# One-core recurrence and two expert layers: list products on GpSimd, joined scan instructions, early maxima

## What was changed

- Scan: both halves of a chunk pass through the four tanh first (the gate of the input now lands in its final buffer, and no longer waits for VectorE to have used the half before); then come one exponential for each channel group over the whole chunk, one square and the root. The last chunk keeps its halves. VectorE forms the gated input of a half in one instruction instead of two.
- Maxima: the row maxima and the minimum over the first nine chunks are taken between the last copies of the scan; what is left afterwards covers the last chunk alone.
- List stage: the product with the tile numbers is made by GpSimd, on a semaphore of its own.
- Between the layers TensorE gets 46 idle products in place of 32.

```diff
--- before.py
+++ after.py
@@ -203,7 +203,6 @@
         q_sb = parts["q"].rearrange("p (b h c) -> p b h c", b=2, h=HB)
         gx_sb = parts["gx"].rearrange("p (b h c) -> p b h c", b=2, h=HB)
         h_sb = parts["h"].rearrange("p (h c) -> p h c", h=HB)
-        th_i = parts["th"].rearrange("p (b c) -> p b c", b=2)
         assert NS % 2 == 0
         rows_w = [w2room[:, 0:CHUNK * HB * RW],
                   w1room[:, 0:CHUNK * HB * RW]]
@@ -341,6 +340,7 @@
             sem("refused_made"), sem("refused_turned"), sem("found_made"), sem("found_summed"))
         size_counted, size_summed, lows_made, lows_pooled = (
             sem("size_counted"), sem("size_summed"), sem("lows_made"), sem("lows_pooled"))
+        tile_named = sem("tile_named")
         emb_rooted, yout_zeroed = sem("emb_rooted"), sem("yout_zeroed")
         redo_step, redo_begun = sem("redo_step"), sem("redo_begun")
         inexact_set = sem("inexact_set")
@@ -563,6 +563,12 @@
             pool.memset(en_wide, 0.0).then_inc(en_cleared, 1)
             store_rows(NS - 1, 1, tiles_of[-1])
 
+            for c, (t0, n) in enumerate(PICKS):
+                pool.wait_ge(hi_made, c + 1)
+                pool.tensor_tensor(named[c % 2][:, 0, :, :, :], ohhi[c % 2],
+                                   tile_b[:, t0:t0 + PICK].rearrange("p (q t) -> p q t", t=2).unsqueeze(2)
+                                   .to_broadcast([P, PICK // 2, T1, 2]), ALU.mult).then_inc(tile_named, 1)
+
             def gather(g, par):
                 if not (isinstance(g, int) and g < 2):
                     pool.wait_ge(xT_ready[0], g - 1)
@@ -695,14 +701,18 @@
                 act.wait_ge(r_T, u + HB)
                 act.activation(decay, banks[:, 0:2, 0:w], ACT.Tanh, scale=0.5).then_inc(r_free, HB)
                 act.wait_ge(i_T, u + HB)
-                act.wait_ge(x_free, u + HB)
-                act.activation(th_i[:, :, 0:w], banks[:, 2:4, 0:w], ACT.Tanh, scale=0.5).then_inc(i_free, HB)
-                act.wait_ge(r_free, u + 2 * HB)
+                act.activation(gx_sb[:, par, :, c0:c0 + w], banks[:, 2:4, 0:w], ACT.Tanh, scale=0.5).then_inc(i_free, HB)
+
+            def decays(s, par, c0, w, units):
+                act.wait_ge(r_free, units)
                 for hf in range(HB):
-                    act.activation(decay[:, hf, :], decay[:, hf, :], ACT.Exp,
-                                   bias=ap_sb[:, 4, hf:hf + 1], scale=ap_sb[:, 4, hf:hf + 1]).then_inc(decay_done, 1)
-                act.wait_ge(decay_done, u + HB)
-                act.activation(q_sb[:, par, :, c0:c0 + w], decay, ACT.Square).then_inc(square_done, 1)
+                    decay = a_sb[:, par, hf, c0:c0 + w]
+                    act.activation(decay, decay, ACT.Exp, bias=ap_sb[:, 4, hf:hf + 1], scale=ap_sb[:, 4, hf:hf + 1]
+                                   ).then_inc(decay_done, 1)
+
+            def squares(par, c0, w, decays):
+                act.wait_ge(decay_done, decays)
+                act.activation(q_sb[:, par, :, c0:c0 + w], a_sb[:, par, :, c0:c0 + w], ACT.Square).then_inc(square_done, 1)
 
             def root(par, c0, w, squares):
                 act.wait_ge(square_done, squares)
@@ -712,13 +722,19 @@
             def stage(s, par, tiles):
                 if not (isinstance(s, int) and s == 0):
                     act.wait_ge(scan_done, 2 * s)
-                for j, n in loads(tiles):
-                    half(s, par, j, n)
                 if isinstance(s, int) and s == NS - 1:
                     for j, n in loads(tiles):
-                        root(par, j * LW, n * P, CHUNK // LOAD * s + j + 1)
+                        half(s, par, j, n)
+                        decays(s, par, j * LW, n * P, units_before(s) + (j + 2) * HB)
+                        squares(par, j * LW, n * P, HB * (s + j + 1))
+                    for j, n in loads(tiles):
+                        root(par, j * LW, n * P, s + j + 1)
                 else:
-                    root(par, 0, CW, CHUNK // LOAD * (s + 1))
+                    for j, n in loads(tiles):
+                        half(s, par, j, n)
+                    decays(s, par, 0, CW, units_before(s + 1) + HB)
+                    squares(par, 0, CW, HB * (s + 1))
+                    root(par, 0, CW, s + 1)
 
             chunks(act, stage)
             act.wait_ge(act_step, 3)
@@ -1119,7 +1135,8 @@
             keep_busy(20, 3)
 
             for c, (t0, n) in enumerate(PICKS):
-                pe.wait_ge(pick_in, 2 * (c + 1))
+                pe.wait_ge(pick_in, c + 1)
+                pe.wait_ge(tile_named, c + 1)
                 pe.wait_ge(low_named, c + 1)
                 for t in range(n):
                     mm = pe.matmul(bank(6)[:, 0:2 * T1].rearrange("p (k r) -> p k r", k=2), ohlo[c % 2][:, t // 2, :, t % 2],
@@ -1233,7 +1250,7 @@
             experts(pe, 0, expert1)
             keep_busy(5)
             ranks(BL1 + 1)
-            keep_busy(32)
+            keep_busy(46)
             turn_x(1, 0, xrow)
             pe.wait_ge(plan_made, 1)
 
@@ -1337,15 +1354,15 @@
 
             later_constants()
 
-            def gate(s, par, j, n, hf):
+            def gate(s, par, j, n):
 
                 u = units_before(s) + j * HB
                 c0, w = j * LW, n * P
                 dve.wait_ge(i_free, u + 2 * HB)
-                dve.wait_ge(x_T, u + hf + 1)
-                dve.scalar_tensor_tensor(out=gx_sb[:, par, hf, c0:c0 + w], in0=th_i[:, hf, 0:w], scalar=1.0,
-                                         in1=bank(4 + hf)[:, 0:w], op0=ALU.add, op1=ALU.mult
-                                         ).then_inc(x_free, 1)
+                dve.wait_ge(x_T, u + HB)
+                dve.scalar_tensor_tensor(out=gx_sb[:, par, :, c0:c0 + w], in0=gx_sb[:, par, :, c0:c0 + w], scalar=1.0,
+                                         in1=ps.rearrange("p (b c) -> p b c", c=512)[:, 4:6, 0:w], op0=ALU.add,
+                                         op1=ALU.mult).then_inc(x_free, HB)
 
             def scan_input(s, par, tiles):
                 w = tiles * P
@@ -1395,14 +1412,12 @@
                 if earlier:
                     scan_input(s - 1, 1 - par, CHUNK)
                     scan_half(s - 1, 1 - par, CHUNK, 0)
-                for hf in range(HB):
-                    gate(s, par, j0, n0, hf)
+                gate(s, par, j0, n0)
                 if earlier:
                     copy_rows(s - 1, 1 - par, CHUNK, 0, 1)
                     scan_half(s - 1, 1 - par, CHUNK, 1)
                     copy_rows(s - 1, 1 - par, CHUNK, 1, 3)
-                for hf in range(HB):
-                    gate(s, par, j1, n1, hf)
+                gate(s, par, j1, n1)
                 if earlier:
                     copy_rows(s - 1, 1 - par, CHUNK, 3, GROUPS)
                     logits(s - 1, 1 - par, CHUNK)
@@ -1444,7 +1459,14 @@
             dve.wait_ge(act_step, 4)
             step(dve.tensor_scalar(embs[:, 2:3], embs[:, 1:2], 1e-6, None, ALU.add))
             dve.reciprocal(embs[:, 3:4], embs[:, 2:3]).then_inc(emb_rooted, 1)
-            last_copies(2, len(LAST_GROUPS))
+            EARLIER = CHUNK * (NS - 1)
+            last_copies(2, 3)
+            dve.wait_ge(scan_done, 2 * NS + 4)
+            dve.wait_ge(logits_made, NS - 1)
+            step.later(dve.tensor_reduce(vmax[:, 0:EARLIER], L[:, 0:EARLIER, :], AX.X, ALU.max))
+            last_copies(3, 4)
+            step.later(dve.tensor_reduce(low, L[:, 0:EARLIER, :].rearrange("p t e -> p (t e)"), AX.X, ALU.min))
+            last_copies(4, len(LAST_GROUPS))
             dve.wait_ge(row_copied, GROUPS * (NS - 1) + len(LAST_GROUPS) + 2)
             dve.tensor_tensor(L[:, CHUNK * (NS - 1):NT, :], rowbuf[1][:, 0:LAST_TILES, 0, 0:E],
                               rowbuf[1][:, 0:LAST_TILES, 1, P:RW], ALU.add).then_inc(logits_made, 1)
@@ -1464,13 +1486,13 @@
                 step(dve.memset(closed_f, 0.0))
 
             real = L[:, 0:NT, :]
-            step.later(dve.tensor_reduce(vmax[:, 0:NT], real, AX.X, ALU.max))
-            step.later(dve.tensor_reduce(low, Lf, AX.X, ALU.min))
+            step.later(dve.tensor_reduce(vmax[:, EARLIER:NT], real[:, EARLIER:NT, :], AX.X, ALU.max))
+            step.later(dve.tensor_reduce(scale, L[:, EARLIER:NTP, :].rearrange("p t e -> p (t e)"), AX.X, ALU.min))
             if NTP > NT:
                 step.later(dve.memset(vmax[:, NT:NTP], BIG))
             step.sync()
             step(dve.tensor_reduce(top, vmax[:, 0:NT], AX.X, ALU.max))
-            step(dve.tensor_scalar(low, low, -1.0, None, ALU.mult))
+            step(dve.tensor_scalar(low, low, scale, -1.0, ALU.min, ALU.mult))
             dve.tensor_tensor(span, top, low, ALU.max).then_inc(span_made, 1)
             step.later(dve.tensor_scalar(bias2_first, steps13[:, :], -QUARTERS[0], 0.5, ALU.mult, ALU.add))
             step(dve.tensor_scalar(cand2_first, steps2[:, :], QUARTERS[0], None, ALU.mult))
@@ -1740,9 +1762,6 @@
```

(3 more changed lines are left out.)

## The computation

```
sig_r, sig_i = sigmoid(r_gate), sigmoid(i_gate)
a_t     = exp(8 * sig_r * log(clip(sigmoid(a_param))))      # decay
norm    = sqrt(max(1 - a_t * a_t, 1e-6))
x_gated = norm * sig_i * x
h = a_t[:, t] * h + x_gated[:, t]                           # over 5056 steps, per sequence
...
# layer 1: 8 logits a row; (row, expert) pairs in falling order of logit are assigned
#          while the expert has room (cap = N // 8); every row goes to one expert
out[mask] = relu(x[mask] @ w1[e]) @ w2[e]
...
# layer 2: expert = argmax of the normalised dots with 8 embeddings; output scaled by its softmax
out[mask] = gate_w[mask, None] * (relu(x[mask] @ w1[e]) @ w2[e])
```

## The kernel as it stood

| what | before |
|---|---|
| median of 3 runs | 1299.06 us (1298.47 to 1301.54) |
| the profiled execution's own time | 1299.91 us |
| its span in the profile | 1298.1 us |
| busy over the span: TensorE, VectorE, ScalarE, GpSimd | 92%, 58%, 54%, 29% |
| scan, 100 to 120 us: busy ScalarE, VectorE, TensorE | 19.81, 18.93, 15.73 of 20 us |
| same stretch: share of the DMA engines, GB/s | 0.93, 330 |
| list stage, 260 to 270 us: busy VectorE, ScalarE, TensorE | 9.80, 4.89, 6.26 of 10 us |
| between the layers, 785 to 790 us: TensorE busy, granted clock | 1.46 of 5 us, 1.00 |
| first products of layer 2, 790 to 795 us: TensorE busy, granted clock | 3.77 of 5 us, 0.68 |

### One profiled run, no edit

The page is one execution under the profiler, slowest core; times in us unless marked ns, Lnnn a source line. Parts: engine busy times, 40 slices in busy tenths (PEclk is TensorE's granted clock), DMA queues, the critical chain, the costliest instruction groups (busy, mean ns, idle before and its releaser), DMA issues.

```text
span 1298.1 us, 27137 instructions
## 1 busy us (share of the span) xinstructions
PE 1193.3 (92%) x9013; PEld 1102.9 (85%) x9015; DVE 757.6 (58%) x1912; ACT 701.9 (54%) x1199; POOL 375.3 (29%) x523
## 2 busy tenths in 40 slices
PE   3877667789999999999999998999999999999997
PEld 3766633269999999999999996899999999999996
DVE  4899877766665666566666665453444535334332
ACT  6999654236666767576666673243443434334332
POOL 0000000035444454444544421322322222223222
PEclk8999889899999999999999999999999999999999
DMA  6798453022222222222313107231222313111111
GB/s 238 248 319 308 171 191 99 32 82 70 75 78 76 74 79 73 80 74 74 105 51 106 49 26 204 85 104 45 77 88 90 109 47 109 44 41 41 45 45 40
DMA packets 59436, 129.62 MB, mean 100 GB/s; under 512 B 7782, under 2 KB 34671, under 8 KB 59344
## 3 DMA queue, kind: packets, MB, share of 16 engines
q1 hardware_dynamic: 40128, 75.13, 17.4%
q0 software_dynamic: 18224, 53.02, 12.7%
q10 hardware_dynamic: 992, 0.28, 0.1%
HBM read 95.14 MB, written 35.10 MB: 100 GB/s over the span
## 4 chain that ended last, share of the span: by engine, by line
PE 80%; DVE 9%; issue 5%; ACT 2%; DMA 1%; SPq 1%; DVEq 0%; POOL 0%; ACTq 0%; POOLq 0%
PE ps L1155 12%; PE ps L1159 12%; PE ps L1156 12%; PE ps L1194 12%; PE ps L1179 6%; PE ps L1180 6%; PE ps L1178 6%; PE ps L1193 5%; PE ps L1141 3%; PE ps L1021 2%; DVE arena L1346 1%; PE ps L931 1%; PE ps L1197 1%; PE ps L947 1%; PE ps L939 1%
## 5 line engine op out<-in xcount | busy, mean ns | idle before, releaser
L1155 PE MATMUL ps<-xTh,w1h 128*128 128x256 f32 x1312 | 375.4, 286 | 4.7 <-issue 2.8
L1159 PE MATMUL ps<-xTl,w1h 128*128 128x256 f32 x1312 | 371.9, 283 | 0.2 <-DVE xTl L1759 0.2
L1156 PE MATMUL ps<-xTh,w1l 128*128 128x256 f32 x1312 | 371.7, 283 | 0.0
L1876 DVE SCALAR_TENSOR_TENSOR hidl<-ps,hidh 128x512 fp32r<-128x512 f32 x328 | 225.6, 691 | 224.5 <-ACT hidh L808 223.3
L808 ACT ACTIVATE hidh<-ps 128x512 fp32r<-128x512 f32 x328 | 194.9, 595 | 243.5 <-PE ps L1159 243.5
L1155 PEld LDWEIGHTS ps<-xTh,w1h 128*128 128x128 f32 x1312 | 251.3, 192 | 5.6 <-issue 3.2
L1156 PEld LDWEIGHTS ps<-xTh,w1l 128*128 128x128 f32 x1312 | 251.8, 192 | 1.7
L1159 PEld LDWEIGHTS ps<-xTl,w1h 128*128 128x128 f32 x1312 | 251.7, 192 | 0.4 <-DVE xTl L1759 0.4
L1194 PE MATMUL ps<-w2hl,hidh 128*128 128x512 f32 x672 | 239.0, 399 | 1.4 <-DVE hidl L1876 1.4
L1178 PE MATMUL ps<-w2hl,hidh 128*128 128x264 f32 x640 | 184.8, 289 | 0.0
L1179 PE MATMUL ps<-w2hl,hidh 128*128 128x264 f32 x640 | 182.8, 286 | 0.0
(11 more groups left out here) (344 smaller groups left out, 1772.7 us busy)
## 6 DMA issues: line engine op xcount, KB each, us to landing
w1room<-in_moe_w_dram SPq DMA_DIRECT2D x16, 1024.0 KB, 5.1
w2room<-in_moe_w_dram SPq DMA_DIRECT2D x16, 1024.0 KB, 5.6
w1room<-y_rows POOLq DMA_DIRECT2D x43, 258.0 KB, 3.1
arena<-in_r_gate_dram SPq DMA_DIRECT2D x19, 512.0 KB, 5.1
arena<-in_i_gate_dram SPq DMA_DIRECT2D x19, 512.0 KB, 6.1
arena<-in_x_dram SPq DMA_DIRECT2D x19, 512.0 KB, 7.0
arena<-in_moe_w_dram SPq DMA_DIRECT2D x8, 1024.0 KB, 5.3
h_rows<-w2room POOLq DMA_DIRECT2D x5, 1024.0 KB, 7.3
```

The lines of the kernel that those rows point to most:

```text
L1155: pe.matmul(o, wh, xTh[:, hf, :], start=(hf == 0), stop=False)
L1156: pe.matmul(o, wl, xTh[:, hf, :], start=False, stop=False)
L1159: mm = pe.matmul(o, wh, xTl[:, hf, :], start=False, stop=(hf == HB - 1))
L1876: dve.scalar_tensor_tensor(out=hidl[:, 2 * fp:2 * fp + 2, :].rearrange("p c t -> p (c t)"), in0=bank(fp), scalar=0.0, in1=hidh[:, 2 * fp:2 ...
```

## Measured

Run time went up by 0.6%.

The changed kernel takes 1307.96 us (median of five runs) against 1299.22 us before; the ratio is 1.006, with a 95% interval of 1.0035 to 1.0085. The change made the kernel slower by about 8 us. One of the five runs, at 1363.14 us and a granted clock of 0.838, was disturbed and is not in the ratio; the other four lie between 1305.23 and 1312.09 us. The profiled execution took 1305.23 us, with a span of 1303.8 us against 1298.1 us; it is the quickest of the five, so the trace shows 5.7 us of the loss and not all of it.

A forecast was written before the change was run, and what follows sets the result against it. It took ScalarE, capped by VectorE, to limit the scan, and VectorE to pace the list stage. Scan 2.5, maxima 0.6 and idle products 1.5 us less, list stage 2.5 us more: 2 us less, 1297 us; range 1290 to 1306 us.

The forecast's parts named there:

- 2.5 us more for the list stage: List stage: four rounds with the product on GpSimd, between 3 us earlier and 3 us later, taken as 2.5 us more.
- the slow half of the product's bounds: List stage: GpSimd's product of 1600 elements takes 1.9 us, up to 3.9 us if the second input costs as much again.
- the strongest way to slower: List stage: GpSimd's product and VectorE's comparisons exclude each other; four rounds 24 instead of 13 us, 1305 us; chance a third.
- 1.5 us less from fourteen more idle products between the layers: Between the layers: the products fill most of TensorE's 3.54 us idle before transposes at clock 0.68; 1.5 us less.
- the joined scan and the early maxima, 3.1 us less together: Scan: 2.5 us less over eight chunks; maxima: two 0.81 us reductions move into gaps between copies, 0.6 us less.
- 0.35 was the cap: Scan: VectorE, busy 18.93 of 20 us, caps the gain near 0.35 us a chunk.
- the 0.4 us that was reckoned: Scan: 0.4 us of new waiting, as TensorE must refill the bank while only one tanh runs.

## Afterwards

### Why the prediction was wrong

The prediction was 1297 us in a range of 1290 to 1306 us; the kernel took 1307.96 us. The main cause of the outcome is that GpSimd's product and VectorE's comparisons, which each read two tensors from SBUF, exclude each other, so that the move made a round of the list stage (twenty tiles) 4.95 us long instead of 3.34 us. Alone, the move made the kernel slower by 0.5% (ratio 1.005, 1.0036 to 1.0065); with it taken out of the change, the loss was gone (0.9995, 0.9985 to 1.0004).

**The step that failed: 2.5 us more for the list stage, from the slow half of the product's bounds plus some hindrance.** The trace shows 8.17 us more for that stage. The prediction took a rate from a GpSimd copy, got 1.9 to 3.9 us for the product, and treated the hindrance as a small addition. The product alone takes 2.86 us, inside those bounds and below the old round of 3.34 us; without hindrance the round need not have grown (that was not run). The hindrance was the whole price: with VectorE's tables in PSUM, so that it reads one SBUF tensor, the product took 2.85 us beside a busy VectorE; with both tables in SBUF it took 4.03 us, and VectorE's smaller comparison 2.85 us instead of 0.99 us. The prediction named this as the strongest way to slower, with a round of 6 us and 10 us more; the real round is 4.95 us. It is nearly the sum of the product and the two comparisons at their own times, 2.86 + 0.99 + 1.49 = 5.34 us, with a little overlap at each handover. The mechanism was the one that had been given a third.

The prediction said that no row showed the two engines together. None of the rows that it had picked did, but the trace of the kernel before did: in layer 1, 29 GpSimd copies of one element a partition begin while VectorE subtracts two float32 tensors from SBUF, and each lasts until 0.04 us after the subtraction ends, 0.65 to 1.26 us, where the other 47 take 0.17 to 0.22 us. A copy of 512 elements takes 0.61 to 0.64 us beside a VectorE instruction with one of its inputs in PSUM. With these rows it deserved more than a third.

The Trainium skill's page "SBUF — State Buffer", section "Who interferes with whom", says that a VectorE instruction with two SBUF inputs contends with a GpSimd instruction that reads SBUF. These traces agree: with two SBUF inputs VectorE's comparison went from 0.99 to 2.85 us and GpSimd's product from 2.86 to 4.03 us, and with one input in PSUM neither was held up (1.82 us in every round, and 2.85 us). The Trainium skill's page "GPSIMD Engine Reference", section 3.1, gives 4497 ns for a two-input float32 operation of 2048 elements, from which an estimate for 1600 is 3.5 us; the measured 2.86 us, for 16-bit data, is below it.

**A consequence that the prediction left out: TensorE's clock.** Ahead of the later rounds TensorE now waits 2.1 to 3.3 us instead of 0.5 to 1.6 us, the granted clock falls to 0.63 in the stretch where it was 0.86, and the last sums and the idle products behind them take 1.55 us more than before. The first transposes of layer 1 come right behind those idle products, so this is on the path, and it is part of the 8.17 us.

**The step with the wrong sign: 1.5 us less from fourteen more idle products between the layers.** Alone, they make the kernel slower, by a ratio of 1.0014 (1.0003 to 1.0025). They were to keep the clock up, and in four of the five traces with 46 of them they did: layer 2's first block took 7.8 to 8.7 us instead of 9.2 to 10.3 us (in the kernel with that change alone it ran at a clock of 1.00 instead of 0.68). In the fifth, with the product back on VectorE, the clock was 0.67 there in spite of them, and the block took 9.2 us. That the gain stays was wrong. In the same four traces the third block takes 15.2 to 16.2 us instead of 12.1 to 13.4 us: in the kernel with that change alone TensorE waits there for rows to land and for VectorE, which splits values into a high and a low part, 2.16 us instead of 1.35 us for the latter, and goes on at a clock of 0.81 to 0.85 instead of 1.00. From the start of layer 2 to its fourth block it is 36.1 us on the mean of the five traces with 46 products and 34.2 us on the mean of the three with 32, so they cost about 1.8 us, and 1.1 us in the trace of the changed kernel. Why a first block that ends earlier makes the third one longer was not tried out. With the product back on VectorE and the joined scan in place, 46 products against 32 made a larger difference, 1298.66 against 1293.93 us; the profiles of these two show only 1.3 us, and that gap opens in layer 1, ahead of the idle products, so why the medians differ by that much stays open.

**What held, and came out larger: the joined scan and the early maxima, 3.1 us less together.** With only these two left of the change the kernel took 1293.93 us, 5.0 us less than before (ratio 0.9963, 0.995 to 0.9977). In the traces a chunk goes from 13.37 to 13.1 us, 0.27 us less where 0.35 was the cap, with the new wait of ScalarE for TensorE at 0.33 us, near the 0.4 us that was reckoned; the early maxima save 1.14 us instead of 0.6. From the first tanh to the end of the maxima it is 148.6 to 150.3 us in the three profiled executions with the old scan and 143.7 to 146.9 us in the five with the new one, 4.6 us less on the mean, so nearly all of the 5 us lies there. The prediction counted eight chunks alike and left out the first, which goes from 15.7 to between 14.5 and 14.8 us. The profiled executions of the kernel before and of the changed kernel show only 3.2 us: in the changed kernel's, two early chunks took 14.08 and 14.35 us, and in the other one took 14.30. Why single chunks run long was not traced, and that 3.2 us is so near to the predicted 3.1 us is chance.

The parts fit together roughly: by the ratios of the single parts, 0.5 and 0.14 less 0.37 give 0.27% more; the whole measured 0.6%, with an interval from 0.35 to 0.85%. By the traces, 8.2 and 1.8 less 4.6 give 5.4 us, near the 5.7 us by which the two profiled spans differ; the medians differ by about 8 us. Between the intervals there is no contradiction, but the exact sharing is not settled.

### What to carry to other kernels

Before a product moves from VectorE to GpSimd, look at what VectorE does in the same microseconds: if both read two tensors from SBUF, reckon their times as a sum, not as a maximum, and expect VectorE to be slowed as well (here 4.95 us a round, near the sum of 5.34 us). Search the trace at hand for a GpSimd instruction whose duration varies, and see which VectorE instruction ran beside the long ones. In this case one operand of VectorE in PSUM let the two run side by side, but as float32 it cost the rate of the 16-bit table (1.82 against 0.99 us). And a gain at the start of a TensorE-bound stage counts only if the next transfers are early too: follow one event through several blocks before it is entered into the sum.

### What was not expected

- Reading the comparisons' table from PSUM as float32 made them 1.82 us instead of 0.99 us (1600 elements) and 2.81 instead of 1.49 us (2560 elements), which used up all that the parallel run gave: 1306.45 us in one run.
- The blocked engine's record counts the blocking as its own duration: the profile shows GpSimd and VectorE both busy (4.03 and 3.65 us) in stretches where one of them stood still. Nothing in the idle column tells of it; only the comparison with a lone instance (2.86 and 0.99 us) does. So busy time alone does not tell which engine sets the pace.
- More idle work for TensorE, at an idle place, made the kernel slower by 0.14%, although in that kernel's trace the clock rose where it was meant to, from 0.68 to 1.00.
